# Two of eleven products in a round of the second layer, split into row halves that stand side by side

## The edit

The products A13 by X32 (into the bank fifth) and A23 by X31 (into fourth) are no longer six whole matmuls one after the other. Each of their matmuls is cut by rows: in the first turn rows 0 to 63 of the one stand beside rows 64 to 127 of the other, in the second turn, after the product A23 by X32 into chain, the rows are exchanged. The second turn waits for the first (`halves_done`), since it adds into the same banks from the other rows. The bank chain is now finished before fifth and fourth, and VectorE's sums and the waits on them are put in that order.

```diff
+            def times_halves(q, turn, one, other):
+
+                slot = factor_slot(q)
+                for w_part, x_part in ((HI, HI), (HI, LO), (LO, HI)):
+                    last = []
+                    for i, (to, a, x) in enumerate((one, other)):
+                        rows = slice((i ^ turn) * HP, (i ^ turn) * HP + HP)
+                        at = w_part * FACTOR_HALF + (a - 1) * P
+                        last.append(nc.tensor.matmul(to[:, :], slot[rows, at:at + P], x2_part(x, x_part)[rows],
+                                                     start=False, stop=(w_part == LO and turn == 1),
+                                                     skip_group_check=True))
+                return last
...
                 times(q, fifth, S4, X22)
-                times(q, fifth, A13, X32, stop=True).then_inc(sum_ready, 1)
-                times(q, fourth, A23, X31, stop=True).then_inc(sum_ready, 1)
+                pair = (fifth, A13, X32), (fourth, A23, X31)
+                for last in times_halves(q, 0, *pair):
+                    last.then_inc(halves_done, 1)
                 pe.wait_ge(part_kept, 4 * q + 4)
                 times(q, chain, A23, X32, stop=True).then_inc(sum_ready, 1)
+                pe.wait_ge(halves_done, 2 * (q + 1))
+                for last in times_halves(q, 1, *pair):
+                    last.then_inc(sum_ready, 1)
...
-                        pe.wait_ge(summed, 4 * ((s + 1) * ROUNDS - 1) + max(b - 3, 0))
+                        pe.wait_ge(summed, 4 * ((s + 1) * ROUNDS - 1) + (0, 0, 0, 0, 1, 3, 4, 2)[b])
...
-                    add_part(q, fifth_at, 1, 2)
-                    add_part(q, fourth_at, 3, 3)
-                    add_part(q, chain_at, 2, 4)
+                    add_part(q, chain_at, 2, 2)
+                    add_part(q, fifth_at, 1, 3)
+                    add_part(q, fourth_at, 3, 4)
                     if q % 2:
-                        multiply(q, 1, 1, 1, 2)
-                        multiply(q, 2, 0, 1, 4)
-                        multiply(q, 3, 0, 0, 3)
+                        multiply(q, 1, 1, 1, 3)
+                        multiply(q, 2, 0, 1, 2)
+                        multiply(q, 3, 0, 0, 4)
```

More of the change, by code:

```diff
@@ L292, in attention_ffn_kernel @@
         part_ready, part_kept = sem("part_ready"), sem("part_kept")
+        halves_done = sem("halves_done")
         sum_ready, summed, p_made = sem("sum_ready"), sem("summed"), sem("p_made")
```

## The program it belongs to

```python
def _moe_ref(x, w_in, w_out):            # d_ff 2048
    g = np.maximum(x @ w_in, 0.0) ** 2
    return g @ w_out

def _moe2_ref(x, w_a, w_b, w_out):       # d_ff 1536
    a = x @ w_a
    b = x @ w_b
    return (a * b @ w_out).astype(np.float32)
```

## Where the time went without the edit

| what | value |
|---|---|
| median of three runs | 893.94 us (893.7 to 895.51) |
| the profiled execution | 894.53 us, span 892.8 us |
| TensorE matmuls (PE) | 881.2 us busy, 99% of the span |
| TensorE weight loads (PEld) | 754.5 us |
| VectorE (DVE) | 544.0 us, 61% |
| ScalarE (ACT) | 364.7 us, 41% |
| granted TensorE clock, mean | 0.998 |

### One profiled run, no edit

How to read it: one execution, slowest core, us unless ns; L and a number is a source line. 1 busy time by engine, 2 the same in 40 slices (tenths; PEclk the granted TensorE clock), 3 DMA queues, 4 the chain that set the end, 5 groups by cost and what they waited for, 6 DMA issues and landing times.

```text
span 892.8 us, 16966 instructions
## 1 busy us (share of the span) xinstructions
PE 881.2 (99%) x6848; PEld 754.5 (85%) x6848; DVE 544.0 (61%) x747; ACT 364.7 (41%) x594; POOL 271.4 (30%) x304
## 2 busy tenths in 40 slices
PE   8999999999999999999999999999999999999996
PEld 6788888888888888888888888998888999888996
DVE  8678656555555555434546687765778664777422
ACT  4534433333233333334344554444454444455232
POOL 7355422223222321020004343342344242251131
PEclk9999999999999999999999999999999999999999
DMA  8997536636354231023005121125122024120012
GB/s 140 179 154 153 96 47 126 96 67 95 58 97 86 33 64 55 2 71 124 0 3 175 54 70 45 36 62 177 55 71 62 28 62 115 38 87 10 10 54 71
DMA packets 184028, 67.57 MB, mean 76 GB/s; under 512 B 148493, under 2 KB 182414, under 8 KB 183950
## 3 DMA queue, kind: packets, MB, share of 16 engines
q1 hardware_dynamic: 176912, 61.38, 31.0%
q10 hardware_dynamic: 7038, 5.12, 2.6%
HBM read 52.69 MB, written 9.44 MB: 70 GB/s over the span
## 4 chain that ended last, share of the span: by engine, by line
PE 97%; DMA 0%; ACT 0%; SPq 0%; DVE 0%; issue 0%
PE banks L958 10%; PE banks L959 10%; PE banks L960 10%; PE banks L855 8%; PE banks L839 7%; PE banks L856 7%; PE banks L859 7%; PE banks L840 7%; PE banks L841 7%; PE banks L1007 6%; PE banks L1012 6%; PE banks L1006 6%; PE banks L758 1%; PE banks L734 1%; PE banks L771 1%; PE banks L781 1%
## 5 line engine op out<-in xcount | busy, mean ns | idle before, releaser
L1521 DVE TENSOR_TENSOR partial<-banks,partial 128x512 f32<-128x512 f32 x144 | 98.5, 690 | 81.5 <-PE banks L960 76.3
L1194 ACT ACTIVATE partial<-banks 128x512 f32<-128x512 f32 x144 | 86.3, 599 | 132.6 <-PE banks L960 127.4
L1383 DVE TENSOR_TENSOR g_lo<-banks,g_hi 128x512 fp32r<-128x512 f32 x94 | 65.0, 692 | 115.8 <-ACT g_hi L1056 115.6
L1056 ACT ACTIVATE g_hi<-banks 128x512 fp32r<-128x512 f32 x94 | 56.3, 599 | 148.7 <-PE banks L859 109.4
L855 PE MATMUL banks<-g_hi,weights 128*128 128x512 f32 x288 | 114.9, 399 | 0.0
L839 PE MATMUL banks<-xT,weights 128*128 128x512 f32 x288 | 112.7, 391 | 0.4 <-DVE xT L1388 0.4
L856 PE MATMUL banks<-g_hi,weights 128*128 128x512 f32 x288 | 112.4, 390 | 0.0
L840 PE MATMUL banks<-xT,weights 128*128 128x512 f32 x288 | 112.2, 390 | 0.0
L841 PE MATMUL banks<-xT,weights 128*128 128x512 f32 x288 | 112.2, 390 | 0.0
L958 PE MATMUL banks<-x_parts,factor_slots 128*128 128x512 f32 x264 | 103.0, 390 | 0.1
L959 PE MATMUL banks<-x_parts,factor_slots 128*128 128x512 f32 x264 | 102.9, 390 | 0.0
(11 more groups left out here) (141 smaller groups left out, 1636.5 us busy)
## 6 DMA issues: line engine op xcount, KB each, us to landing
stage<-in_moe_w_a SPq DMA_DIRECT2D x18, 384.0 KB, 3.4
stage<-in_moe_w_b SPq DMA_DIRECT2D x18, 384.0 KB, 3.2
out_raws<-in_moe_w_out SPq DMA_DIRECT2D x36, 192.0 KB, 2.4
rkv<-in_v SPq DMA_DIRECT2D x24, 192.0 KB, 4.5
x_dram<-stage SPq DMA_DIRECT2D x6, 768.0 KB, 3.5
xT<-x_dram SPq DMA_DIRECT2D x6, 768.0 KB, 5.8
xT<-y_pad SPq DMA_DIRECT2D x22, 144.0 KB, 2.7
rkv<-in_k SPq DMA_DIRECT2D x12, 192.0 KB, 3.6
```

What stands on the lines that cost most here:

```text
L1521: nc.vector.tensor_tensor(part, round_banks[q % 2][at][:, :], part, ALU.add).then_inc(summed, 1)
```

## A guess before measuring

TensorE was taken to bound the kernel. Two passages in each of 36 rounds add 14 to 26 us, against at most 2.9 us saved from hidden gaps: 911 us predicted, range 894 to 923 us.

## On the chip

New time over old: 1.0343, so slower.

| what | before | after |
|---|---|---|
| median | 894.55 us (893.7 to 895.51, 4 runs) | 925.29 us (923.89 to 927.24, 4 runs) |
| ratio | | 1.0343, 95% interval 1.0329 to 1.0357 |
| the profiled execution | 894.53 us, span 892.8 us | 927.24 us, span 925.5 us |
| second layer, from its first weight load to the end | 426.9 us | 457.1 us |
| granted TensorE clock, mean | 0.998 | 0.999 |

The kernel became 3.4% slower, 30.7 us. Of the two profiled executions' difference of 32.7 us, 30.2 us lie in the second layer. The other 2.5 us lie in the first layer, which the change does not touch, and the medians do not show them.

The account below looks back on a forecast made before the run.

Parts of the forecast that it names:

- What bounds the kernel: Where the change acts, TensorE's matmuls are 97% of the chain that ended last; reordering VectorE's and ScalarE's sums costs nothing.
- Pairs side by side: In each round, six pairs of 64-row matmuls take about the same 1.36 us as the six whole matmuls they replace.
- 64-column quarter matmuls: First layer: 32 of them take 0.48 us, about 15 ns each against about 27 ns alone, so parts overlap.
- The price of a passage: Changing from whole matmuls to parts and back, twice in each of 36 rounds, costs 14 to 26 us in all.
- low end: 0.2 us a passage: next matmul at least 0.09 us late going in, 0.34 us instead of 0.227 coming back.
- upper end: Up to 0.36 us a passage, with both drains and both weight loads uncovered; 26 us over 36 rounds.
- credit for hidden gaps: Pairs hide at most 13 ns between matmuls, six times a round, 2.9 us; with free passages 891 us; faster 0.14.

## Looking back

### Why the prediction was right in kind and too low in size

**The main cause.** The kernel became 3.4% slower, 30.7 us, because TensorE passes from whole 128-row matmuls to 64-row halves and back twice in each of 36 rounds, and each such passage, in and out, costs about 0.42 us. The second layer alone grew from 426.9 to 457.1 us in the traces; 30.2 us by 72 passages is 0.42 us. With the two products' twelve half matmuls of a round in one stretch, so with one passage a round, the kernel took 910.47 us, 15.3 us above the kernel before: half the passages, half the loss. With the nine other products cut to 64 rows as well, so that the shape does not change within a round, it took 895.7 us, 1.3 us above.

**What bounds the kernel: right.** The prediction held that TensorE sets the time and that the new order of the sums on VectorE and ScalarE costs nothing. With the new order and the new wait, but whole matmuls, the kernel took 894.61 us against 894.45 us before (ratio 1.0001, interval 0.9987 to 1.0015).

**Pairs side by side: right.** It held that six pairs of half matmuls, the two of a pair side by side, take about as long as the six whole matmuls that they replace, judging by the 64-column quarter matmuls in the first layer. With every pair issued twice the time grew by 50.3 us for 216 pairs, 0.233 us each, against 0.227 us for one whole matmul. The pairs are as good as the whole matmuls, and no better: the prediction had allowed for up to 13 ns less a pair, by hiding the gap between one matmul and the next, and that did not appear.

**The price of a passage: the step that failed.** The prediction counted 0.2 to 0.36 us for a passage in and out, 14 to 26 us in all, took off up to 2.9 us for the gaps that the pairs might hide, and said 911 us with 923 us as the upper bound; 925.29 us lies above it. The kind of cost was right, its size was not: a passage cost 0.42 us. Each border has two parts, and both fall due on both sides:

- The first load in the new shape starts 0.32 us behind the start of the last matmul in the old one, both going in (632.39 to 632.71 in the timeline after) and going out (633.28 to 633.60). The next matmul would begin after 0.227 us, so 0.09 us are lost.
- That load is then not hidden by a matmul, and 0.11 us more pass: going out, from the whole matmul's record at 633.60 to the load behind it at 633.71; going in, the second pair starts 0.33 us behind the first (632.71 to 633.04).

Together that is about 0.205 us a border and 0.41 us a passage. The prediction's low end counted the first part only on the way in and the second only on the way out, where the first layer's timeline before showed them; the other two parts cannot be read there, because 128 quarter matmuls stand between the borders in groups, and no row says how long the groups take without a border. The upper end was meant to hold both parts on both sides, but by the same rows these make 2 x (0.09 + 0.11) = 0.40 us and not 0.36; how the 0.36 was added up is not on record. The credit for hidden gaps, which the runs do not show, pulled the sum down further. With 0.41 us a passage and no credit the same sum gives 894.55 + 29.5, about 924 us.

The Trainium skill, "TensorEngine Tiling (Array Packing)", Tiling Modes, says that changing the tiling mode, not only the tile, drains TensorE. The trace agrees as far as it goes: after the change the gap stands at every border of the second layer, 72 entries and 72 exits with 0.36 us each between weight loads, and the run that kept one shape through the round had none within it. Here a border costs 0.205 us. That a drain lies behind both parts of it is not shown.

**An experiment that misled first.** With the two turns joined into one passage a round, but behind the product A23 by X32, which had stood between them, the kernel took 921.73 us, which looks as if the number of passages did not matter. Its timeline named ScalarE's copy in front of that product: moved ahead, the product had lost the matmuls that covered the copy, and TensorE stood 0.28 us a round. With the product left behind the pairs the wait was gone and 910.47 us came out. In the traces a round takes 8.25 us with the product ahead and 7.93 us with it behind, so the wait and the slower matmuls after it cost 0.32 us a round, 11.5 us in all; with the 15.3 us of the passages that is 26.8 of the 27.3 us measured.

### What to carry to other kernels

Two half-row matmuls side by side took the time of one whole matmul here (0.233 us against 0.227 us), so splitting a product whose whole form already fills the rows gained nothing to pay for the change of shape. Where parts are needed, put all of them in one stretch: count the borders between shapes, not the parts, at about 0.2 us a border here. When work is moved to make fewer borders, look at what the moved matmul waits for, since it may have been covered by the ones that now stand behind it.

### What was not expected of the hardware

With the nine other products cut to rows 0 to 63, so that the whole round is in the half shape, matmuls of the pairs are recorded ahead of matmuls that come before them in the program. The timeline of that run, at the first turn:

```profile
634.21 0.39 PE L959 MATMUL banks<-x_parts,factor_slots 64*128 64x512 f32 x1
...
634.22 0.18 PEld L971 LDWEIGHTS banks<-x_parts,factor_slots 64*128 64x128 f32 x1
634.22 0.49 PE L971 MATMUL banks<-x_parts,factor_slots 64*128 64x512 f32 x1
...
634.44 0.39 PE L960 MATMUL banks<-x_parts,factor_slots 64*128 64x512 f32 x1
...
634.55 0.40 PE L971 MATMUL banks<-x_parts,factor_slots 64*128 64x512 f32 x1
634.67 0.39 PE L961 MATMUL banks<-x_parts,factor_slots 64*128 64x512 f32 x1
634.79 0.94 PE L971 MATMUL banks<-x_parts,factor_slots 64*128 64x512 f32 x4
...
635.57 0.39 PE L959 MATMUL banks<-x_parts,factor_slots 64*128 64x512 f32 x1
```

L959, L960 and L961 from 634.21 are the product S4 by X22 on rows 0 to 63; the pairs (L971) follow it in the program, but the first of them is recorded at 634.22, beside its first matmul. The trace does not name the rows of a record. That the early ones are the pairs' halves on rows 64 to 127 is argued: the other products leave these rows free, and rows 0 to 63 are full, for three matmuls of the product, three of the turn and the start of the next product at 635.57 make six slots of 0.227 us. The Trainium skill, "TensorE: Matmul & The Clock Gate", The mechanism, says that matmuls start and end in the order of the program; these records, with the pair's matmul at 634.22 and the earlier product's last at 634.67, show otherwise for the starts between the two row halves, and none of them contradicts it within a half. Whether a longer lead is possible was not tried.
